# Turning the first MLP over: standing weights, 384 moving tokens, and one written order for phase 1

**Profile.** One profiled execution on the slowest core, in us unless ns is written; L12 is line 12 of the kernel. 1 busy time (PEld: TensorE's weight loads), 2 busy tenths in 40 slices (PEclk: granted clock), 3 DMA queues, 4 the chain that ended last, 5 costly groups with the idle time before them and its releaser, 6 DMA issues.

```text
span 1473.0 us, 25936 instructions
## 1 busy us (share of the span) xinstructions
PE 1414.1 (96%) x10164; PEld 1123.3 (76%) x10164; DVE 783.3 (53%) x1809; ACT 528.5 (36%) x1193; POOL 441.5 (30%) x388
## 2 busy tenths in 40 slices
PE   5889999999999999999999999999999999999998
PEld 2557777777777777777777777778878888888887
DVE  7776666666666766666666666664452222122211
ACT  3333333333333333333333333333363333333332
POOL 5443344444334444443344444433000000000000
PEclk9899999999999999999999999999999999999999
DMA  3310000000000000000000000000240000101000
GB/s 125 100 50 12 17 23 23 23 21 20 23 7 23 23 23 23 17 23 22 7 22 23 23 23 18 12 12 7 92 134 22 22 24 20 44 0 43 1 22 22
DMA packets 40294, 43.81 MB, mean 30 GB/s; under 512 B 6000, under 2 KB 34288, under 8 KB 39792
## 3 DMA queue, kind: packets, MB, share of 16 engines
q1 hardware_dynamic: 40176, 42.15, 9.2%
HBM read 32.70 MB, written 9.44 MB: 29 GB/s over the span
## 4 chain that ended last, share of the span: by engine, by line
PE 88%; POOL 5%; DVE 4%; issue 2%; ACT 0%; DMA 0%; ACTq 0%; DVEq 0%
PE bank L1065 20%; PE bank L1111 13%; PE bank L1126 13%; PE bank L1087 11%; PE bank L944 5%; POOL Noff L540 5%; PE bank L1004 3%; PE bank L1017 3%; PE bank L973 3%; PE bank L970 3%; PE bank L1077 2%; PE bank L976 2%; DVE NA L779 2%; PE bank L1014 2%; PE bank L933 2%
## 5 line engine op out<-in xcount | busy, mean ns | idle before, releaser
L540 POOL TENSOR_TENSOR Noff<-NA,const 128x512 f16<-128x512 f32 x336 | 402.0, 1220 | 362.1 <-PE bank L970 214.8
L887 DVE TENSOR_TENSOR g_lo<-gg,g_hi 128x512 fp32r<-128x512 f32 x96 | 66.4, 692 | 296.8 <-ACT g_hi L676 296.8
L795 DVE TENSOR_TENSOR Pm<-bank,ident 128x256 f16<-128x256 f32 x288 | 118.2, 417 | 129.9 <-PE bank L970 129.9
L578 ACT CAST Tm<-bank 128x256 f16<-128x256 f32 x240 | 89.5, 373 | 262.3 <-PE bank L973 262.1
L670 ACT ACTIVATE gg<-bank 128x512 f32<-128x512 f32 x96 | 57.4, 598 | 238.8 <-PE bank L1111 238.8
L578 ACT CAST Tt<-bank 128x256 f16<-128x256 f32 x240 | 87.5, 375 | 116.9 <-PE bank L976 116.2
L1087 PE MATMUL bank<-wo_hi,hT_hi 128*128 128x384 f32 x288 | 119.5, 415 | 0.9 <-DVE hT_lo L845 0.9
L779 DVE TENSOR_TENSOR NA<-bank,const 128x512 f32<-128x512 f32 x96 | 64.3, 689 | 93.2 <-PE bank L944 93.1
L1111 PE MATMUL bank<-xt_hi,w2i_hi 128*128 128x512 f32 x288 | 112.1, 389 | 0.1
L1111 PE MATMUL bank<-xt_lo,w2i_hi 128*128 128x512 f32 x288 | 112.1, 389 | 0.0
L1111 PE MATMUL bank<-xt_hi,w2i_lo 128*128 128x512 f32 x288 | 112.0, 389 | 0.0
(11 more groups left out here) (125 smaller groups left out, 3052.6 us busy)
## 6 DMA issues: line engine op xcount, KB each, us to landing
stage<-w_out SPq DMA_DIRECT2D x7, 768.0 KB, 4.5
k_raw<-k_tok SPq DMA_DIRECT2D x24, 192.0 KB, 2.7
v_raw<-v_tok SPq DMA_DIRECT2D x24, 192.0 KB, 2.6
bqT<-q_col SPq DMA_DIRECT2D x48, 96.0 KB, 2.3
x_col<-x2T SPq DMA_DIRECT2D x24, 192.0 KB, 2.0
xt_lo<-x_col SPq DMA_DIRECT2D x6, 768.0 KB, 4.4
out_col<-ot SPq DMA_DIRECT2D x6, 768.0 KB, 3.5
stage<-w_in SPq DMA_DIRECT2D x3, 1024.0 KB, 5.4
```

The lines of the kernel that those rows point to most:

```text
L540: nc.gpsimd.tensor_tensor(Noff[:, level % 2, hs, :], NA[:, u.par, hs, 0, :], mask, ALU.mult).then_inc(s_pm, 1)
L578: nc.scalar.copy(dst, src).then_inc(s_iea, 1)
L795: nc.vector.tensor_tensor(dst, half_columns(src, level), eye, ALU.add).then_inc(s_iev, 1)
L887: nc.vector.tensor_tensor(g_lo[:, x.f % 4, :], gg[:, x.f % 2, :], g_hi[:, x.f % 4, :].bitcast(F32), ALU.subtract).then_inc(s_glo, 1)
```

**Old kernel.**

| | before |
|---|---|
| median of 3 runs | 1474.35 us (1472.34 to 1474.42) |
| the profiled execution | 1475.04 us |
| its span | 1473.0 us |
| PE (matmuls) busy | 1414.1 us (96%) |
| PEld (weight loads) busy | 1123.3 us (76%) |
| DVE busy | 783.3 us (53%) |
| ACT busy | 528.5 us (36%) |
| POOL busy | 441.5 us (30%) |
| first matmul of phase 2 | at 1075.87 us |

**Reference program.**

```python
# q, k, v: (4 batches, 8 heads, 768 tokens, head_dim 48); beta: (4, 8, 768), all float32
k_n = k / (np.linalg.norm(k, axis=-1, keepdims=True) + 1e-06)
for t in range(S):                                    # state: (B, H, 48, 48), starts at zero
    y[:, :, t] = np.einsum('bhd,bhde->bhe', q[:, :, t], state)
    v_old = np.einsum('bhde,bhd->bhe', state, kt)
    state = state + bt[:, :, :, None] * np.einsum('bhd,bhe->bhde', kt, vt - v_old)
x = y.transpose(0, 2, 1, 3).reshape(3072, 384)
# first MLP, d_ff 1536
xn = x / np.sqrt(np.mean(x * x, axis=-1, keepdims=True) + 1e-06) * rms_g
g = xn @ w_gate
x2 = (g * (1.0 / (1.0 + np.exp(-g))) * (xn @ w_val)) @ w_out
# second MLP, d_ff 2048
h = x2 @ w2_in
out = (h * np.tanh(np.log1p(np.exp(h)))) @ w2_out
```

**Modification.**

- First MLP: the weights stand and tiles of 384 tokens (three units) move. The hidden values come out with the hidden index on the partitions, so T0 to T2 and X2T go; `h_hi` and `h_lo` are made from `hid` in SBUF. Gain `rms_g` is folded into w_gate and w_val as they are split. A tile has 12 chunks of 128 hidden columns, each with 3 pieces G, 3 V and 3 O of three matmuls; the O pieces run one chunk behind.
- Phase 1 follows one written order, `SLOT`, in which m2 and m3 are two and three pieces of the MLP. Inversion steps take all 8 heads; the MLP's pieces begin a quarter of a slot after slot 4, where slot s holds the inversion of unit s, the chain of s-1 and the transpose of s-2.
- The chain has one PSUM bank, and the products with the state are left out where a sequence begins or its end makes them needless. beta is multiplied into v in place. w2 is split in smaller pieces in the slots after unit 24, and the warm matmuls go to three units, one a step.

```diff
+SLOT = ("XT m2 KB m2 GA KS m3 GB p2 m3 TT p2 m3 P1 p2 m2 P2 p1 U1 m1 TZ2 p2 m3 P3 p1 NU TZ3 p2 m3 P4 p1 TR m1 TZ4 p2 m3 "
+        "P5 p2 Y TZ5 SQ m3 P6 KU m1 p1 TZ6 n4 m3 P7 n3 m2 Z7 n3 m1 n3").split()
+PER_SLOT = sum(int(t[1:]) for t in SLOT if t[0] == "m")
...
+def mlp_stream(chunks):
+
+    for c in range(chunks + 1):
+        kinds = "GV" if c < chunks else ""
+        for kind in kinds + ("O" if c else ""):
+            for i in range(3):
+                yield kind, c - (kind == "O"), i
...
+    UPT = 3
+    TW = UPT * P
+    F1 = DFF // P
+    CHUNKS = UNITS // UPT * F1
...
+    LATE = 4
+    SHIFT = PER_SLOT // 4
+    LAST_SLOT = LATE + (len(STREAM) + SHIFT - 1) // PER_SLOT
+    KEEP_WARM = 3
...
+        X = bank[0:2]
+        psC, psG, psV = bank[2:5]
+        psO = bank[5:8]
...
+        def slots(do):
+
+            weights, weights2 = iter(W_STEPS), iter([("x", 0, i) for i in range(KT)] + [("w", *s) for s in W2I_STEPS])
+            for s in range(-1, LAST_SLOT + 1):
+                piece = PER_SLOT * (s - LATE) - SHIFT
+                p_at = n_at = 0
+                for token in SLOT:
+                    kind, num = token.rstrip("0123456789"), token.lstrip("ABCDEFGHIJKLMNOPQRSTUVWXYZmnp")
+                    if kind == "m":
+                        for _ in range(int(num)):
+                            if 0 <= piece < len(STREAM):
+                                do["m"](*STREAM[piece])
+                            piece += 1
+                        if 0 <= s < LATE:
+                            step = next(weights, None)
+                            if step:
+                                do["W"](*step)
+                        if s > UNITS:
+                            step = next(weights2, None)
+                            if step:
+                                do["W2"](*step)
...
         @block.gpsimd
...
+            def masks(u):
                 for level in range(1, LEVELS + 1):
                     for half in range(HALVES):
-                        ab = "ab"[half]
                         if level == 1:
-                            pool.wait_ge(s_iev, iev(u, f"GA{2 * half + 1}"))
-
-                        if level > 2:
-                            pool.wait_ge(s_imm, imm(u, f"P{level - 2}{ab}"))
-                        elif u.back(1).exists():
-                            pool.wait_ge(s_imm, imm(u.back(1), f"P{LEVELS + 1 - level}{ab}"))
+                            pool.wait_ge(s_na, 4 * u + 2 * half + 2)
                         if level == 3:
-                            pool.wait_ge(s_tt1, u.count(HALVES, half + 1))
+                            pool.wait_ge(s_tt1, 2 * u + half + 1)
+                        elif level > 3:
+                            pool.wait_ge(s_p, 6 * u + level - 3)
+                        elif u >= 1:
+                            pool.wait_ge(s_p, 6 * (u - 1) + (6 if level == 1 else 5))
...
         @block.scalar
...
+            def high(c):
+                act.wait_ge(s_hid, c + 1)
+                if c >= 2:
+                    act.wait_ge(s_om, c - 1)
+                nc.scalar.copy(h_hi[:, c % 2, :], hid[:, :]).then_inc(s_hhi, 1)
...
         @block.tensor
...
+            def P_(u, level):
+                pe.wait_ge(s_mask, mask_n(u, level, 1))
+                if level == 2:
+                    pe.wait_ge(s_tm1a, u + 1)
+                    pe.wait_ge(s_tm1b, u + 1)
+                else:
+                    pe.wait_ge(s_tc, 5 * u + level - 2)
+                dst = level_bank("P", level)
+                for h in range(H):
+                    mm = nc.tensor.matmul(dst[:, h * P // 2:(h + 1) * P // 2], Noff[:, level % 2, h, :], columns(Tm[:, h, :], level, 0),
+                                          start=True, stop=True)
+                mm.then_inc(s_p, 1)
+                warm(u)
...
+            def mlp(kind, c, i):
+                t, f = c // F1, c % F1
+                cols = slice(f * P, (f + 1) * P)
+                if kind == "O":
...
+                    for n, (w, x) in enumerate(((wo_hi, h_hi), (wo_lo, h_hi), (wo_hi, h_lo))):
+                        mm = nc.tensor.matmul(psO[i][:, 0:TW], w[:, f, cols], x[:, c % 2, :],
+                                              start=(f == 0 and n == 0), stop=(f == F1 - 1 and n == 2))
...
+                for n, (w, x) in enumerate(((hi, xT_hi), (lo, xT_hi), (hi, xT_lo))):
+                    mm = nc.tensor.matmul(ps[:, 0:TW], w[:, i, cols], x[:, t % 2, i, :], start=(i == 0 and n == 0),
+                                          stop=(i == KT - 1 and n == 2))
```

More of the change, by code:

```diff
@@ L94 @@
+PER_SLOT = sum(int(t[1:]) for t in SLOT if t[0] == "m")
+RSQRT = ["half", "guess"] + [op + i for i in "012" for op in ("xy", "xyy", "y")]
 PREP = ["sum"] + RSQRT + ["len", "eps", "inv", "nb", "nbk", "kn"]
-CHAIN = ["KS", "U1", "NU", "TR", "Y", "KU"]
 NORM = ["ms"] + RSQRT + ["xn"]
[L99 to L105, removed]
@@ L349, in weight_parts @@
                 return wv_hi[:, k, :], wv_lo[:, k, :]
-            rows = slice(FT * k, FT * (k + 1))
+            rows = slice(4 * k, 4 * (k + 1))
             return wo_hi[:, rows, :].rearrange("p t n -> p (t n)"), wo_lo[:, rows, :].rearrange("p t n -> p (t n)")
-        W_STEPS = [("weights", (n, i)) for n in range(len(W_CHUNKS)) for i in range(W_SPLIT)]
-        SET_UP = {-2: W_STEPS[:len(W_STEPS) // 2], -1: W_STEPS[len(W_STEPS) // 2:]}
         X_SPLIT = (6, 8, 10)
-        W2_T = 4
-        W2_CHUNKS = [("i", k) for k in range(KT)] + [("o", c) for c in range(F2 // W2_T)]
@@ L377, in w2_split @@
[L377 to L392 removed]
+        W2I = KT * DFF2 // CW
@@ new lines, in build, with weight2_parts @@
+        W2_CHUNKS = [("i", n) for n in range(W2I)] + [("o", c) for c in range(F2 // 2)]
+        W2I_STEPS = [(n, i) for n in range(W2I) for i in range(2)]
+        W2O_STEPS = [(n, i) for n in range(W2I, len(W2_CHUNKS)) for i in range(2)]
+        W2O_EARLY = 4
+        def weight2_parts(n, i):
+            kind, c = W2_CHUNKS[n]
+            if kind == "i":
+                k, at = c // 2, c % 2 * CW + i * CW // 2
+                cols = slice(at, at + CW // 2)
+                return w2i_hi[:, k, cols], w2i_lo[:, k, cols], stage2[:, n % 2, i * CW // 2:(i + 1) * CW // 2]
+            f = 2 * c + i
+            return w2o_hi[:, f, :], w2o_lo[:, f, :], stage2[:, n % 2, i * DM:(i + 1) * DM]
@@ new lines, in store_out, with weights, weights2 @@
+            def store_out(t):
+                sp.wait_ge(s_oa, 2 * t + 2)
+                sp.wait_ge(s_od, t + 1)
+                sp.dma_start(out_col.rearrange("(k p) t -> p k t", p=P)[:, :, t * TILE:(t + 1) * TILE], ot[:, :, :]).then_inc(s_out, 16)
+            def weights(n, i):
+                if i == W_SPLIT - 1 and n + 2 < len(W_CHUNKS):
+                    load_w(n + 2)
+            def weights2(what, n, i):
+                if what == "w" and i == 1:
+                    load_w2(n + 2)
@@ new lines, in prep, with U1_, Y_, XT @@
+            def prep(step, u):
+                if step == "kn" and u + 1 < UNITS:
+                    load_k(u + 1)
+                    load_beta(u + 1)
+            def U1_(u):
+                if u + 2 < UNITS:
+                    load_v(u + 2)
+            def Y_(u):
+                if u + 2 < UNITS:
+                    load_q(u + 2)
+            def mlp(kind, c, i):
+                if kind == "V" and c >= F1 + 1 and c % F1 == 1:
+                    store_x2(c // F1 - 1, i)
+            def XT(u):
+                if u == UNITS - 1:
+                    sp.wait_ge(s_xTm, UNITS)
+                    load_w2(0)
+                    for n in (0, 1):
+                        sp.wait_ge(s_x2s[n], 16 * KT)
+                    load_x(0)
+                    load_w2(1)
@@ new lines, in _ @@
+            load_k(0)
+            load_beta(0)
+            sp.dma_start(ident[:, :], consts).then_inc(s_const, 16)
+            sp.dma_start(const16[:, :, :], consts16.rearrange("p (n c) -> p n c", n=2 + LEVELS)).then_inc(s_const, 16)
+            load_v(0)
+            sp.wait_ge(s_ready, 1)
+            load_q(0)
+            sp.dma_start(g_col[:, :], rms_g).then_inc(s_const, 16)
+            load_w(0)
+            load_w(1)
+            load_v(1)
+            load_q(1)
+            slots({"m": mlp, "W": weights, "W2": weights2, "prep": prep, "norm": none, "XT": XT, "KB": none, "GA": none, "GB": none,
+                   "TT": none, "P1": none, "P": none, "TZ": none, "Z7": none, "KS": none, "U1": U1_, "NU": none, "TR": none,
+                   "Y": Y_, "KU": none, "SQ": none})
@@ L500, in _ @@
+            sp.wait_ge(s_vm, CHUNKS)
+            load_x(1)
+            for i in range(KT):
+                store_x2(UNITS // UPT - 1, i)
+            for n in range(W2I + 2, len(W2_CHUNKS)):
+                load_w2(n)
+            for n in (0, 1):
+                sp.wait_ge(s_x2s[n], 16 * UNITS // 2)
             for c in range(TILES - 2):
-                sp.wait_ge(s_hm, Tile(c).count(F2, F2))
-                carry()
```

(225 more changed lines are left out.)

1004 lines of the change are left out of this document (351 added, 653 removed).

**Outcome.** Slower: a run takes 3.2% more time than it did.

The changed kernel took 1520.71 us (median of 4 runs, 1514.93 to 1525.64) against 1473.34 us before: a ratio of 1.032, with a 95% interval from 1.028 to 1.036. It is slower by 47 us, where 1420 us was forecast. Its profiled execution took 1514.93 us and has a span of 1513.1 us.

The account below looks back on a forecast made before the run. TensorE was taken to bound the kernel. From 1474 us, savings of 30, 8, 21, 10 and 5 us and costs of 20 and 5 us gave 1425, shaded to 1420 for fewer keep-warm matmuls; range 1388 to 1450 us.

Parts of the forecast that it names:

- the MLP gains nothing from being turned over: First MLP, phase 1: streams the same columns, 451 us before and 451 us after, so no gain by itself.
- the step that less work would remain: TensorE, first 1,076 us: transposes 30 us less, fp32r returns 8, grouping the MLP into fewer stretches 21, state products 10.
- the terms for transposes, returns to fp32r and products left out: Phase 1: 288 + 72 transposes 30 us, 96 fp32r returns 8, fewer MLP stretches 21, state products an estimated 10.
- the step from work to time: Phase 1: TensorE's removed work was subtracted directly from the kernel's 1474 us.
- 5 us of waits: TensorE's steady waits, 4.2 us in 150 before, might shrink by 5 us.
- The lag: MLP starts 4.25 slots after the first inversion instead of two; 2.25 further thin slots cost about 20 us idle.
- The splitting of the second MLP's weights near the end: Done in one slot near the end, it may hold ScalarE on transfers, adding 5 us.
- Phase 2, which was taken as unchanged: Phase 2 keeps its order and shapes, so the change acts only in the first 1,076 us.
- The way to a slower kernel that the forecast named: Whole 8-head steps, one chain bank: TensorE waits 4 us more in 22 slots, about 1,505 us; chance of slower 0.09.

**Why the prediction was wrong.**

1420 us was forecast, within 1388 to 1450, with 0.88 for faster; the kernel took 1520.71 us, 3.2% more than before.

**What held.** The forecast said that the MLP gains nothing from being turned over, as it streams the same columns, and that held: 384 moving columns are still 0.17 us a step. So did the step that less work would remain. In a slot with inversion, chain and MLP, TensorE was busy for 41.0 us before; after, in a variant with nine extra matmuls that kept the clock full, it is 38.8 us less their 2.1, that is 36.7 us. That is 4.3 us less, where the terms for transposes, returns to fp32r and products left out came to about 3.1 us a slot (69 us over 22).

**What failed: the step from work to time.** The sum took those 69 us off the time, and 5 us of waits besides, as if the rest of the slot would close up. It did not: a slot took 42.4 us before and 42.1 us after. This is the main cause of the measured outcome: over the 19 slots from unit 4 to the last, some 64 us were to go and 6 went, and that is 58 of the 89 us between the forecast change (49 us less) and the one of the spans (40 us more). The 4.3 us came back as 2.4 us of idle time (3.4 against 1.0) and about 2 us of half clock. In the middle of the slot TensorE waited 2.2 us before P2, the product of the inversion's second level, in 18 slots, 39.6 us in all. P2 needed a copy by ScalarE; that stood behind the making of h_hi (the high part of the MLP's hidden values), h_hi waited for hid (those values), and hid stood on VectorE behind small steps of the preparation that took up to 1.1 us each while GpSimd made masks. With those steps moved behind P2, this wait went to nothing and the kernel took 1494.1 us; a like wait of 28.3 us in all came up one level later, behind the same steps. So the cause of the wait is the one written order, which VectorE, ScalarE and TensorE each go through in turn, and the queue on a half-idle engine does not show in a share of busy time: VectorE was 69% busy in such a slot (28.9 of 42 us).

**The clock was not in the sum at all.** Behind the 2.2 us wait the granted clock was 0.54 to 0.61 for about 4 us and then 1.00 again; in nine of 19 slots it was half for some 7 us. With nine independent matmuls put into the wait, the clock stayed at 1.00, the slot fell from 42.1 to 39.9 us and the kernel from 1520.7 to 1480.4 us, though TensorE's own work had grown. So the half clock in these slots hangs on the idle time. Idle time of this length is not its only occasion: before the change, with no wait over 1.0 us, four of the 19 slots held a stretch at half clock too and were 1.6 us longer for it. The Trainium skill, page "TensorE: Matmul & The Clock Gate", section "What's actually happening", says: "the default state is throttled, and activity releases the throttle". The trace agrees in direction: the clock was 1.00 up to and 1 us past the wait, then about half, and 1.00 again after nearly 4 us in which TensorE was busy throughout.

**The lag was priced too low.** Tiles of three units make the MLP start 4.25 slots behind the first inversion instead of about 2. The end, from the last inversion to phase 2, grew from 84.5 to 127.3 us, by 43 us, and the front, which no longer held an MLP, gave back only 4 us (unit 4 at 182.8 instead of 186.5). Front and end together cost 39 us. The forecast held 20 us for this, on the ground that a full slot takes 44 us and one without the MLP 28. A full slot takes 42.4 us, and the second figure was far off: up to unit 4 slots without the MLP took 39.3 us on average (25.7 to 182.8 us for four), partly at granted clocks down to 0.5. With nine matmuls in the wait and the MLP started 2.5 slots earlier, on the tokens of the tile before and with keep-warm matmuls in one unit fewer, the kernel took 1449.7 us instead of 1480.4; in the profiled executions phase 2 began 27 us earlier. At these 11 us a slot of lag, 2.25 slots are an estimated 25 us. What the other 14 of the 39 us are is open; the front alone differed by up to 12 us at unit 4 between executions of kernels with nearly the same work there (180.5 to 192.5 us).

**Smaller terms.** The splitting of the second MLP's weights near the end was put at 5 us. TensorE waited there for 5.4 us once, while a copy by ScalarE waited for the store of the MLP's output, which stood in SyncE's queue behind loads of these weights; another wait of 2.8 us near it was for hid. Phase 2, which was taken as unchanged, took 403.9 us instead of 397.1.

**The way to a slower kernel that the forecast named** was this one: whole 8-head steps and one chain bank would leave TensorE waiting 4 us more in each slot, for 1,505 us. What was lost is about as much, 4.3 us a slot, but not for that reason: TensorE waited only 2.4 us more, the rest is the clock, and too little work beside the steps was not the mechanism at P2, as moving VectorE's small steps alone took that wait away. That its 1,505 us lies near the 1520.7 measured is in part luck.

**What to carry to other kernels.**

Before taking removed work off the time of an engine that is 97% busy, follow what its next product needs through the queues of the other engines, as the new order puts it: a small step ahead of a copy costs its full length if a matmul stands behind it. Price a wait on TensorE with the half-clock stretch that can follow it, here about as much again as the wait; where the wait can't be moved, independent matmuls in it are worth trying. And where a tile grows to several units of a chain, count the work that moves behind the last link; here front and end together came to 39 us for 2.25 slots of lag, and moving the MLP forward gave back 11 us a slot.

**What the runs showed of the hardware.**

Behind a wait of 2.2 us came some 3.5 to 7 us at about half clock, in all 18 slots that held it, and it was gone when the wait was filled. Before the change, the longest wait in a slot was 1.0 us; fifteen of those slots had a granted clock of 1.00, and four had 0.96, with some 3.5 us at about half clock. What set these four apart was not tried.

VectorE's steps on 128x8 numbers took 0.15 to 0.17 us at their shortest and 0.6 to 1.13 us while GpSimd's 1.2 us masks ran; the preparation's `nbk` (128x384) took 1405 ns on average after the change, and 549 ns before. The Trainium skill, page "SBUF — State Buffer", section "Who interferes with whom", gives a shared port pair of VectorE and GpSimd, taken as an exclusive lock for a whole instruction. The trace agrees: no slow step of 128x8 numbers was longer than one mask. No run here took the masks away, so the cause was argued from the overlap in the traces.

Phase 2 runs the same 1,728 matmuls in the same order, at a granted clock of 1.00 in both, and yet made 435 in 100 us instead of 443 (before the change first, then after):

```profile
1176.00:1276.00 100.00, 100.00 (x443) 82.84 (x442) 19.80 (x30) 31.89 (x53) 0.00 (x0) 1.00 0.07 24
1209.00:1309.00 100.00, 100.00 (x435) 81.40 (x434) 19.70 (x29) 32.74 (x55) 0.00 (x0) 1.00 0.07 24
```

Several of its tiles, those of the tokens and of w2_out among them, are declared in another order and size after the change, so they lie at other places in SBUF. Whether that is the reason was not tried; it is 7 of the 40 us between the spans.
